# Six products for the third value block, and two moved steps, in a fused mLSTM and mixer kernel

## The chip, the cores and the metric

The kernel runs on one core of one Trainium2 chip. The metric is the device time of one execution in microseconds (us); the numbers below are medians of a few executions. A core has five engines with an instruction stream each: TensorE (PE in the profile, with its weight loads as PEld), VectorE (DVE), ScalarE (ACT), GpSimd (POOL) and SyncE (SP). The engines wait for one another through semaphores. Transfers are issued here from SyncE's and ScalarE's queues.

## The reference, cut to what matters

Three stages follow each other, with B = 2, H = 8, S = 768, D = 40 and a model width of H·D = 320.

```python
# 1: mLSTM with output gate, per head, step by step in t
m_new = max(f[t] + m, i[t])
C = exp(f[t] + m - m_new) * C + exp(i[t] - m_new) * outer(v[t], k[t])     # n likewise with k
y[t] = sigmoid(o[t]) * (C @ q[t]) / max(abs(n @ q[t]), 1)
...
# 2: mixer: over tokens (768 -> 256 -> 768), then over channels (320 -> 1536 -> 320)
u = x + transpose(relu(transpose(x) @ w_tok1) @ w_tok2)
x2 = u + relu(u @ w_ch1) @ w_ch2
...
# 3: gated projection
gate_pre = causal convolution of x2 over 5 tokens, per channel, with conv_w
out = (sigmoid(gate_pre) * (x2 @ w_val)) @ w_out
```

## The kernel before, in words

**Numbers in two parts.** TensorE multiplies float32 operands that were rounded first (`F32R`). To keep precision, a value is held as a high part (`_hi`, rounded) and a low part (`_lo`, what the rounding left), and a product is made of three: hi·hi, hi·lo and lo·hi. The width 320 is two blocks of 128 columns and one of 64. For the 64 left over the kernel uses all 128 rows: the activations repeat the 64 rows, and a "stacked" weight tile (`_st`) holds the high part of the weights in its upper 64 rows and the low part in its lower 64. Two products with it (by x_hi and by x_lo) are enough where full blocks need three. So a matrix product over the model width is 3 + 3 + 2 = 8 products (`over_model`). ScalarE writes the high parts (`make_hi`), VectorE and GpSimd subtract for the low parts (`make_lo`); `split[p]` counts when weight p is ready.

**Stage 1** works in chunks of 128 tokens: 12 units u (6 of batch 0, then 6 of batch 1). The sums of the gates over the tokens, `G_rows`, are written to DRAM (`G_dram`) and read back for each unit as a broadcast over all partitions (`G_all`, two buffers, by `G_chunk`). SyncE's queue is written out by hand: `k_chunk`, `q_chunk`, `kn_chunk` and `v_chunk` load a unit's keys, queries, keys by token and values; each waits until the unit two or three before has used the buffer. Units 0 and 1 don't need the broadcast from DRAM.

**Stages 2 and 3** run in four passes q = 0 to 3 of 384 tokens each. A pass has 13 steps i: step i makes hidden tile i (`channel_hidden`, eight products of 384 columns into one of two `shared` PSUM banks), and `channel_out` multiplies the hidden tile of two steps before into three banks `h_ps`. ScalarE takes a hidden tile's high part (`h_hi`, L868), VectorE its low part (`h_lo`, L1143), and that frees the bank. The two banks are handed out in the fixed order of `shared_bank_jobs`. Stage 3 of pass q − 1 is spread over the steps of pass q by small tables: the transposes of its x2 at steps 2 and 3 (`turn`), the convolution by VectorE at steps 3 to 8, the three value blocks at steps 8 to 10 (`value`, `VAL_AT`), the projections at steps 11 and 12 (`project`). Behind a value block d come `gated_product` (VectorE), `gated_hi` (ScalarE) and `gated_low` (VectorE), which make gv_hi and gv_lo. Batch 1 of stage 1 runs inside pass 0, and its output gate's sigmoid (`output_gate`, L714) on ScalarE at steps 0, 1 and 4 of pass 1. Passes 0 and 2 begin with the token mixing. Stage 3 of the last pass has nothing to hide behind and stands at the end (the tail); there two thirds of the convolution are VectorE taps, and one third is on TensorE with the diagonal tiles that ScalarE makes at step 10 of pass 1 (`make_diag`).

```python
LOAD_AT = {(0, 5): 2, (0, 6): 3, (1, 0): 6, (1, 4): 7, (1, 5): 8}
HI_AT = {(0, 3): 0, (0, 4): 1, (0, 6): 2, (1, 0): 5, (1, 2): 6, (1, 5): 7, (1, 6): 8}
...
    if q == 1 and i in GATE_AT:
        output_gate(1, slice(2 * GATE_AT[i], 2 * GATE_AT[i] + 2))
```

Pieces 7 and 8 are the weights of the value and of the output projection; (b, n) is chunk n of batch b. Both are loaded to the same staging buffer, so the load of piece 8 waits for both low parts of piece 7.

ScalarE evaluates Exp and Sigmoid from different tables, and a switch is an instruction of its own (ACT_TABLE_LOAD), put ahead of the first activation that needs it. `spark` is a one-column tile whose sigmoid does nothing but bring the table early at the kernel's start.

Of the kernel before, what the change touches and what calls it, by code (L numbers as in the profile page):

```python
# [39 lines left out]
P = 128  # L40
# [78 lines left out]
def build(nc, qT, kT, kn, vn, on, fg, ig, gates, tok1, tok2, ch1, ch2, val, wout, conv, ident, masks, out):  # L119
# [5 lines left out]
    with ctx:  # L125
# [60 lines left out]
        spark = early("spark", [P, 1])  # L186
# [43 lines left out]
        ident_r = sb("ident_r", [P, P], F32R)  # L230
        conv_sb = sb("conv_sb", [P, 3, KW])
# [3 lines left out]
        w_col = sb("w_col", [P, NC * B * H])  # L235
        den = sb("den", [P, H])
# [94 lines left out]
        gv_lo_ready = sem("gv_lo_ready")  # L331
        out_ready = sem("out_ready")
# [103 lines left out]
        def _(sp):  # L436
# [50 lines left out]
            def chunk(u):  # L487
                if u > 2:
                    G_chunk(u)
                k_chunk(u)  # L490
                q_chunk(u)
                if u % NC < NC - 1:
                    kn_chunk(u)
                v_chunk(u)
# [15 lines left out]
            sp.dma_start(G_dram[:, :], G_rows[:]).then_inc(G_saved, 16)  # L510
            sp.wait_ge(G_saved, 16)
            G_chunk(2)
            sp.dma_start(tok1_sb[:].rearrange("p (c e) -> p c e", e=E_TOK),
                         tok1.rearrange("(c p) e -> p c e", p=P)).then_inc(tok1_in, 16)
            for u in range(2, NU):
                chunk(u)
                if u == 3:
                    piece(sp, 0)
                if u == 4:
                    piece(sp, 1)  # L520
                if u == 5:
                    sp.dma_start(conv_sb[:], conv).then_inc(conv_in, 16)
# [32 lines left out]
        def make_lo(eng, p, which="both"):  # L555
# [15 lines left out]
            if which in (0, 1):  # L571
                (raw, hi, lo), = pairs
                half = slice(which * raw.shape[1] // 2, (which + 1) * raw.shape[1] // 2)
                eng.tensor_tensor(lo[:, half], raw[:, half], hi[:, half].bitcast(F32),  # L574
                                  ALU.subtract).then_inc(split[p], 1)
# [121 lines left out]
        def _(act):  # L697
            def make_hi(p):
# [5 lines left out]
                todo = [(raw, hi) for raw, hi, _ in pairs] + ([stacked] if stacked else [])  # L704
                for raw, hi in todo:
                    last = act.activation(hi, raw, ACT.Copy)  # L706
# [31 lines left out]
            def attention(b, n):  # L738
# [43 lines left out]
            def gated_hi(q, d):  # L782
# [3 lines left out]
                act.activation(gv_hi[:, d, :], gate[:, d, :], ACT.Copy).then_inc(gv_hi_ready, 1)  # L786

# [130 lines left out]
        def _(dve):  # L918
# [155 lines left out]
            def tap(q, d, k):  # L1074
                xt, w = x2[:, d, k:k + T], conv_sb[:, d, k:k + 1]
                if k == 0:
                    dve.wait_ge(conv_in, 16)
                    if q > 0:

                        dve.wait_ge(gv_lo_ready, 3 * q)  # L1080
                        dve.wait_ge(gv_hi_ready, 3 * q)
                    return dve.tensor_scalar(gate[:, d, :], xt, w, None, ALU.mult)
# [18 lines left out]
            def gated_low(q, d):  # L1101
                dve.wait_ge(gv_hi_ready, 3 * q + d + 1)
                dve.tensor_tensor(gv_lo[:, d, :], gate[:, d, :], gv_hi[:, d, :].bitcast(F32),
# [93 lines left out]
        def _(pe):  # L1197
# [207 lines left out]

            def value(q, d):
                ps = begin(("val", q, d))
                if d == 0:
                    pe.wait_ge(split[7], 2)
                    pe.wait_ge(x2_lo_ready, 3 * (q + 1))  # L1410
                products(ps[:, 0:T], over_model(val_hi, val_lo, val_st, tile_cols(d), x2_hi, x2_lo)
                         ).then_inc(shared_full, 1)

            def project(q, t):
                ps = begin(("out", q, t))
                if t == 0:
                    pe.wait_ge(split[8], 2)
                    pe.wait_ge(gv_lo_ready, 3 * (q + 1))
                terms = []
# [3 lines left out]
                terms += [(gv_hi[:, 2, tile_cols(t)], out_st[:]), (gv_lo[:, 2, tile_cols(t)], out_st[:])]  # L1423
# [118 lines left out]
            for o in range(3):  # L1542
                products(ps_of(("val", q, o))[:, 0:T],
                         over_model(val_hi, val_lo, val_st, tile_cols(o), x2_hi, x2_lo)).then_inc(last_full, 1)
            for d in range(3):
                w_hi, w_lo = (out_hi[:, d, :], out_lo[:, d, :]) if d < 2 else (out_st[:], None)
# [6 lines left out]
                pe.wait_ge(gv_lo_ready, 3 * q + d + 1)  # L1553
                for t in range(TT):
                    last = pe.matmul(ps_of(("out", q, t))[:, 0:DM], gv_lo[:, d, tile_cols(t)], w_hi,
# [46 lines left out]
```

## Time and profile before

| | |
|---|---|
| median of 3 runs | 274.98 us (274.62 to 275.45) |
| the profiled execution | 275.0 us, of which 273.2 us are its span, from the first to the last instruction |
| TensorE busy | 262.7 us (96%), 2046 matmuls |
| VectorE, ScalarE, GpSimd busy | 162.1, 115.7, 92.6 us |
| granted TensorE clock | 0.999 over the span |

Busy time of TensorE is modelled and matmuls overlap, so 96% doesn't mean that nothing can be gained; gaps and the spacing of starts tell more. In the rows below a time in brackets is the idle time of the engine ahead of the instruction, with what ended it.

### The profile page before, as it was taken

The page shows a single profiled execution, that of the slowest core. Times are in us where ns is not written, and L with a number is a line of the kernel's source. Part 1 is how long each engine was busy: PE and PEld are TensorE (multiplying, and loading weights), DVE is VectorE, ACT ScalarE, POOL GpSimd, SP SyncE. Part 2 cuts the span into 40 slices and gives each one's busy share as a digit, 9 for nine tenths or more (in the row PEclk, how much of TensorE's full clock was granted, in tenths as well). Part 3 has the DMA queues.
Part 4 walks back from the last instruction along what each step waited for, and adds up shares of the span by engine and source line. Part 5 has one row for each costly group of instructions (what it writes and reads, how often), then busy time and mean ns, then how long its engine had stood idle before and what let it go on. Part 6 is the DMA issues. An engine that isn't in the chain of part 4 may idle for free.

```text
span 273.2 us, 5354 instructions
## 1 busy us (share of the span) xinstructions
PE 262.7 (96%) x2046; PEld 246.3 (90%) x2046; DVE 162.1 (59%) x380; ACT 115.7 (42%) x223; POOL 92.6 (34%) x104
## 2 busy tenths in 40 slices
PE   8999888999999999989999999999999999999994
PEld 8988676788899999989999998999999999999884
DVE  5679974666855765547964225446742168743583
ACT  3664762657455325464336224322232342232632
POOL 3136898506959411285419100000040000050400
PEclk9999999999999999999999999999999999999999
DMA  7699978866833202200000010000000100000012
GB/s 215 191 289 326 321 251 274 285 176 197 265 131 123 75 2 86 74 0 1 2 0 1 30 45 0 2 0 0 2 0 24 50 0 2 1 0 1 30 45 72
DMA packets 14969, 24.53 MB, mean 90 GB/s; under 512 B 1632, under 2 KB 11072, under 8 KB 14944
## 3 DMA queue, kind: packets, MB, share of 16 engines
q1 hardware_dynamic: 10512, 17.49, 20.1%
q10 hardware_dynamic: 4432, 6.70, 7.3%
q8 instruction: 16, 0.26, 0.4%
q14 instruction: 9, 0.07, 0.1%
HBM read 22.18 MB, written 2.02 MB: 89 GB/s over the span
## 4 chain that ended last, share of the span: by engine, by line
PE 83%; DVE 5%; ACT 5%; issue 3%; POOL 3%; ACTq 0%; POOLq 0%; DVEq 0%
PE shared L1211 30%; PE h_ps L1388 23%; PE hv_ps L1230 3%; PE hv_ps L1234 3%; PE shared L1347 3%; PE s_ps L1459 2%; PE h_ps L1320 2%; PE s_ps L1320 2%; PE s_ps L1272 2%; PE h_ps L1453 2%; DVE prob L978 2%; PE shared L1286 1%; PE shared L1332 1%; PE s_ps L1262 1%; PE shared L1351 1%
## 5 line engine op out<-in xcount | busy, mean ns | idle before, releaser
L1143 DVE SCALAR_TENSOR_TENSOR h_lo<-shared,h_hi 128x384 fp32r<-128x384 f32 x48 | 26.7, 557 | 38.8 <-ACT h_hi L868 38.4
L1388 PE MATMUL h_ps<-ch_hi,h_hi 128*128 128x320 f32 x144 | 45.5, 316 | 0.0
L868 ACT ACTIVATE h_hi<-shared 128x384 fp32r<-128x384 f32 x48 | 23.4, 489 | 50.3 <-PE shared L1211 47.4
L1388 PE MATMUL h_ps<-ch_hi,h_lo 128*128 128x320 f32 x144 | 44.5, 309 | 0.0
L1388 PE MATMUL h_ps<-ch_lo,h_hi 128*128 128x320 f32 x144 | 44.3, 308 | 0.0
L1211 PE MATMUL shared<-u_hi,ch_hi 128*128 128x384 f32 x96 | 32.9, 343 | 0.1
L1211 PE MATMUL shared<-u_lo,ch_hi 128*128 128x384 f32 x96 | 32.5, 339 | 0.0
L1211 PE MATMUL shared<-u_hi,ch_lo 128*128 128x384 f32 x96 | 32.5, 338 | 0.0
L1083 DVE SCALAR_TENSOR_TENSOR gate<-x,conv_sb,gate 128x384 f32<-128x384 f32 x44 | 28.4, 655 | 2.3 <-ACT gate L900 1.2
L1388 PEld LDWEIGHTS h_ps<-ch_hi,h_hi 128*128 128x128 f32 x144 | 27.1, 188 | 0.4 <-issue 0.2
L1388 PEld LDWEIGHTS h_ps<-ch_lo,h_hi 128*128 128x128 f32 x144 | 27.1, 188 | 0.0
L1388 PEld LDWEIGHTS h_ps<-ch_hi,h_lo 128*128 128x128 f32 x144 | 27.0, 188 | 0.0
L736 ACT ACTIVATE prob<-prob 128x512 f32<-128x512 f32 x24 | 15.0, 630 | 20.2 <-DVE prob L978 20.1
L991 DVE TENSOR_TENSOR prob<-s_ps,prob 128x512 f32<-128x512 f32 x24 | 15.8, 686 | 11.2 <-PE s_ps L1272 8.0
L978 DVE SCALAR_TENSOR_TENSOR prob<-G_all,A_col,h_ps 128x128 f32<-128x128 f32 x80 | 21.6, 341 | 0.5 <-DVE y L1046 0.3
L574 POOL TENSOR_TENSOR ch_lo<-stage,ch_hi 128x640 fp32r<-128x640 f32 (+1 forms) x10 | 16.6, 1674 | 15.3 <-ACT ch_hi L706 15.3
L1211 PEld LDWEIGHTS shared<-u_hi,ch_hi 128*128 128x128 f32 x96 | 18.0, 188 | 1.0 <-DVEq L1011 0.5
L1230 PE MATMUL hv_ps<-qs,apart 128*41 128x128 f32 x160 | 16.1, 276 | 2.2 <-DVE apart L1005 1.5
L1234 PE MATMUL hv_ps<-prob,v_in 128*41 128x128 f32 x192 | 18.0, 273 | 0.0
L1211 PEld LDWEIGHTS shared<-u_hi,ch_lo 128*128 128x128 f32 x96 | 18.0, 188 | 0.0
L1211 PEld LDWEIGHTS shared<-u_lo,ch_hi 128*128 128x128 f32 x96 | 18.0, 188 | 0.0
L646 POOL COPY x<-x 128x12 f32<-128x12 f32 x2 | 0.4, 195 | 46.9 <-DVE gate L1083 46.9
(202 smaller groups left out, 577.4 us busy)
## 6 DMA issues: line engine op xcount, KB each, us to landing
G_all<-G_scratch SPq DMA_DIRECT2D x10, 512.0 KB, 4.7
v_in<-vn SPq DMA_DIRECT2D x12, 164.0 KB, 5.3
k_in<-kT SPq DMA_DIRECT2D x24, 80.0 KB
q_in<-qT SPq DMA_DIRECT2D x24, 80.0 KB
stage<-ch ACTq DMA_DIRECT2D x3, 640.0 KB, 5.2
out<-o_sb SPq DMA_DIRECT2D x12, 160.0 KB, 1.8
kn_in<-kn SPq DMA_DIRECT2D x10, 160.0 KB, 5.2
stage<-ch ACTq DMA_DIRECT2D x2, 768.0 KB, 5.3
```

Source lines behind the costliest of these rows:

```text
L574: eng.tensor_tensor(lo[:, half], raw[:, half], hi[:, half].bitcast(F32), ALU.subtract).then_inc(split[p], 1)
L736: act.activation(prob[w % 4][:], prob[w % 4][:], ACT.Exp).then_inc(exp_ready, 1)
L868: act.activation(h_hi[i % 3][:], ps_of(key)[:, 0:T], ACT.Relu).then_inc(hi_ready, 1)
L978: last = dve.scalar_tensor_tensor(out=prob[(2 * u + g) % 4][:, tile_cols(j)], in0=G, scalar=A_col[:, col:col + 1], in1=mask_sb if u <= 1 e ...
L991: dve.tensor_tensor(prob[w % 4][:], s_ps[g][:], prob[w % 4][:], ALU.mult).then_inc(prob_ready, 1)
L1083: return dve.scalar_tensor_tensor(out=gate[:, d, :], in0=xt, scalar=w, in1=gate[:, d, :], op0=ALU.mult, op1=ALU.add)
L1143: took(dve.scalar_tensor_tensor(out=h_lo[i % 3][:], in0=ps_of(key)[:, 0:T], scalar=0.0, in1=h_hi[i % 3][:].bitcast(F32), op0=ALU.max, op1= ...
L1211: last = pe.matmul(out_ap, w, x, start=(n == 0), stop=(n == len(terms) - 1))
L1230: pe.matmul(hv_ps[64 * g:64 * g + D1, tile_cols(j)], apart[v % 2][:, g, j * D1:(j + 1) * D1], qs[v % 2][:, tile_cols(j)], start=True, stop ...
L1234: last = pe.matmul(hv_ps[64 * g:64 * g + D1, tile_cols(j)], v_in[v % 3][:, g * HG + j, :], prob[(2 * v + g) % 4][:, tile_cols(j)], start=( ...
L1320: last = pe.matmul(tok_ps[b][e][:, 0:DM], a[:, w], x, start=(c == 0 and n == 0), stop=(c == NC - 1 and n == len(terms) - 1))
L1388: last = pe.matmul(h2_ps[t][:, 0:DM], a[:, tile_cols(t)], w[:, f, :], start=(f == 0 and n == 0), stop=(f == FT - 1 and n == 2))
```

## The change

It does four things.

The third value block (the 64 columns left over) is no longer computed twice in the same way. Its weight tile now holds high weights in the first 64 columns and low weights in the other 64 (`val_hi[:, :, DM:DX]`, made in place by GpSimd), so that x_hi and x_lo by that one tile make a block whose upper 64 rows are the high weights' product and whose lower 64 rows are the low weights': two products for each full block of rows in place of three, two for the stacked one, six in all (`value_products`). The stacked tile's second half is zero there.

The gate multiplies both halves. The projection of the block then needs the high output weights for both halves in its gv_hi product (`out_twice`, one more copy by ScalarE), and its gv_lo tile becomes: rows 0 to 63 the low part (VectorE, now 64 rows), rows 64 to 127 a rounded copy of the upper gate rows (ScalarE, `gv_below_ready`).

A sigmoid on `spark` is put on ScalarE at chunk 5 of batch 1, and `spark` gets a place of its own.

On SyncE the token weights and the keys and queries of unit 2 go ahead of the broadcast of unit 2.

```diff
-                if u > 2:
-                    G_chunk(u)
+                G_chunk(u)
...
             sp.dma_start(G_dram[:, :], G_rows[:]).then_inc(G_saved, 16)
+            sp.dma_start(tok1_sb[:].rearrange("p (c e) -> p c e", e=E_TOK),
+                         tok1.rearrange("(c p) e -> p c e", p=P)).then_inc(tok1_in, 16)
+            k_chunk(2)
+            q_chunk(2)
             sp.wait_ge(G_saved, 16)
             G_chunk(2)
-            sp.dma_start(tok1_sb[:].rearrange("p (c e) -> p c e", e=E_TOK),
-                         tok1.rearrange("(c p) e -> p c e", p=P)).then_inc(tok1_in, 16)
-            for u in range(2, NU):
+            kn_chunk(2)
+            v_chunk(2)
+            for u in range(3, NU):
...
+            elif which == "pairs" and PIECES[p][0] == "val":
+                raw = pairs[0][0].rearrange("p (c d) -> p c d", d=DX)
+                eng.tensor_tensor(val_hi[:, :, DM:DX], raw[:, :, DM:DX], val_hi[:, :, DM:DX].bitcast(F32), ALU.subtract)
+                eng.tensor_tensor(val_lo[:, :, 0:2 * P], raw[:, :, 0:2 * P], val_hi[:, :, 0:2 * P].bitcast(F32),
+                                  ALU.subtract).then_inc(split[p], 1)
...
+                if PIECES[p][0] == "out":
+                    todo.append((stacked[0], out_twice[:]))
...
+                if (b, n) == (1, NC - 1):
+                    act.activation(spark[:], spark[:], ACT.Sigmoid)
...
                 act.activation(gv_hi[:, d, :], gate[:, d, :], ACT.Copy).then_inc(gv_hi_ready, 1)
+                if d == 2:
+                    act.activation(gv_lo[64:P, d, :], gate[0:64, d, :], ACT.Copy).then_inc(gv_below_ready, 1)
...
+                r = slice(0, 64 if d == 2 else P)
+                dve.tensor_tensor(gv_lo[r, d, :], gate[r, d, :], gv_hi[r, d, :].bitcast(F32),
                                   ALU.subtract).then_inc(gv_lo_ready, 1)
...
+            def value_products(ps, d):
+
+                if d < 2:
+                    return products(ps[:, 0:T], over_model(val_hi, val_lo, val_st, tile_cols(d), x2_hi, x2_lo))
+                pairs = [(val_hi[:, c, 2 * P:DX], x[:, c, :]) for c in range(2) for x in (x2_hi, x2_lo)]
+                return products(ps[:, 0:T], pairs + [(val_st[:, 2 * P:DX], x[:, 2, :]) for x in (x2_hi, x2_lo)])
...
                     pe.wait_ge(gv_lo_ready, 3 * (q + 1))
+                    pe.wait_ge(gv_below_ready, q + 1)
...
-                terms += [(gv_hi[:, 2, tile_cols(t)], out_st[:]), (gv_lo[:, 2, tile_cols(t)], out_st[:])]
+                terms += [(gv_hi[:, 2, tile_cols(t)], out_twice[:]), (gv_lo[:, 2, tile_cols(t)], out_st[:])]
...
+    val_parts = stacked(wide)
+    val_parts[2, :, DM:DX] = 0.0
```

SyncE's queue behind the save of the gate sums, before (the number behind a name is that of its buffer):

```order
L510 DMA G_scratch<-G_rows 96x128 [waits G_rows_ready]
L468 DMA G_all_103<-G_scratch 128x1024 [waits G_saved]
L513 DMA tok_sb<-tok 128x6x256
L445 DMA k_in_96<-kT 40x512 [waits s_ready]
L445 DMA k_in_96<-kT 40x512
L458 DMA q_in_94<-qT 40x512 [waits s_ready]
L458 DMA q_in_94<-qT 40x512
L485 DMA kn_in_98<-kn 128x320 [waits shared_full]
L476 DMA v_in_102<-vn 128x328
```

and the same place in the changed kernel, whose line numbers are its own:

```order
L511 DMA G_scratch<-G_rows 96x128 [waits G_rows_ready]
L512 DMA tok_sb<-tok 128x6x256
L447 DMA k_in_95<-kT 40x512 [waits s_ready]
L447 DMA k_in_95<-kT 40x512
L460 DMA q_in_93<-qT 40x512 [waits s_ready]
L460 DMA q_in_93<-qT 40x512
L470 DMA G_all_102<-G_scratch 128x1024 [waits G_saved]
L487 DMA kn_in_97<-kn 128x320 [waits shared_full]
L478 DMA v_in_101<-vn 128x328
```

The broadcast G_all moved behind five issues, two of which wait for unit 0's scores (s_ready).

ScalarE from the split of the value weights to the output gate of batch 1, before:

```order
L706 ACTIVATE val_st<-stage_64 128x384
L429 DMA stage_64<-wout 128x3x320 [waits split7]
L868 ACTIVATE h_hi_88<-shared 128x384 [waits ch2_done,shared_full]
...
L706 ACTIVATE out_hi<-stage_64 128x640 [waits split5,stage_in0]
L706 ACTIVATE out_st<-stage_64 128x320
...
L868 ACTIVATE h_hi_86<-shared 128x384 [waits ch2_done,shared_full]
L714 ACT_TABLE_LOAD
L714 ACTIVATE o_sig<-o_sig 128x640 [waits o_in]
L868 ACTIVATE h_hi_87<-shared 128x384 [waits ch2_done,shared_full]
```

and in the changed kernel:

```order
L718 ACTIVATE val_st<-stage_64 128x384
L766 ACT_TABLE_LOAD
L766 ACTIVATE spark<-spark 128x1
L431 DMA stage_64<-wout 128x3x320 [waits split7]
L884 ACTIVATE h_hi_87<-shared 128x384 [waits ch2_done,shared_full]
...
L718 ACTIVATE out_hi<-stage_64 128x640 [waits split5,stage_in0]
L718 ACTIVATE out_st<-stage_64 128x320
L718 ACTIVATE out_twice<-stage_64 128x320
...
L884 ACTIVATE h_hi_85<-shared 128x384 [waits ch2_done,shared_full]
L726 ACTIVATE o_sig<-o_sig 128x640 [waits o_in]
```

The table load and the sigmoid on spark now stand ahead of the load of the output weights, and none is left ahead of o_sig.

## Rows read from the trace of the kernel before

**Rows 1.** The page's first line: span, instructions.

```profile
span 273.2 us, 5354 instructions
```

**Rows 2.** Waits of PE from 115 to 270 us: total us, times, longest.

```profile
PE shared L1403 <- DVE h_lo L1143: 0.7, 1, 0.7
PE shared L1538 <- ACT o_sb L793: 0.4, 1, 0.4
PE shared L1347 <- ACT a_hi L804: 0.2, 1, 0.2
```

**Rows 3.** Timeline of ACT at the start of pass 1: start, us, what.

```profile
119.01 1.28 ACT L714 ACT_TABLE_LOAD   x1
120.31 0.74 ACT L714 ACTIVATE o_sig<-o_sig 128x640 f32<-128x640 f32 x1
120.95 0.47 ACT L868 ACTIVATE h_hi<-shared 128x384 fp32r<-128x384 f32 x1
```

**Rows 4.** Timeline of DVE there.

```profile
121.46 0.56 DVE L1143 SCALAR_TENSOR_TENSOR h_lo<-shared,h_hi 128x384 fp32r<-128x384 f32 x1 [1.87 <-ACT h_hi L868]
```

**Rows 5.** Timeline of PE there: last products of hidden tiles 1 and 2, transpose.

```profile
119.52 0.34 PE L1211 MATMUL shared<-u_lo,ch_st 128*128 128x384 f32 x1
...
120.98 0.34 PE L1211 MATMUL shared<-u_lo,ch_st 128*128 128x384 f32 x1
122.07 0.55 PE L1403 MATMUL shared<-ident_r,h 128*128 128x128 f32 x3 [0.75 <-DVE h_lo L1143]
```

**Rows 6.** Timeline of ACT in the last steps of pass 0.

```profile
107.88 0.51 ACT L706 ACTIVATE val_st<-stage 128x384 fp32r<-128x384 f32 x1
...
111.30 0.49 ACT L868 ACTIVATE h_hi<-shared 128x384 fp32r<-128x384 f32 x1 [2.91 <-DVE val_st L569]
...
114.69 0.46 ACT L706 ACTIVATE out_st<-stage 128x320 fp32r<-128x320 f32 x1
```

**Rows 7.** Timeline of PE in pass 1: third value block, next block, first projection.

```profile
147.68 0.33 PE L1211 MATMUL shared<-x_hi,val_hi 128*128 128x384 f32 x1
...
149.07 0.31 PE L1388 MATMUL h_ps<-ch_hi,h_hi 128*128 128x320 f32 x1
...
151.80 0.31 PE L1211 MATMUL shared<-out_hi,gv_hi 128*128 128x320 f32 x1
```

**Rows 8.** Timeline of ACT there.

```profile
148.27 1.57 ACT L779 ACTIVATE diag<-ident_r,conv_sb 128x128 f32<-128x128 f32 x5
...
152.00 0.49 ACT L868 ACTIVATE h_hi<-shared 128x384 fp32r<-128x384 f32 x1 [1.61 <-PE shared L1211]
```

**Rows 9.** Timeline of DVE there.

```profile
150.42 0.95 DVE L1103 TENSOR_TENSOR gv_lo<-gate,gv_hi 128x384 fp32r<-128x384 f32 x1 [0.59 <-ACT gv_hi L786]
```

**Rows 10.** Timeline of all engines in the tail, third gated block.

```profile
267.67 0.53 ACT L786 ACTIVATE gv_hi<-gate 128x384 fp32r<-128x384 f32 x1 [1.09 <-DVE gate L1099]
...
268.23 0.56 DVE L1103 TENSOR_TENSOR gv_lo<-gate,gv_hi 128x384 fp32r<-128x384 f32 x1 [0.59 <-ACT gv_hi L786]
...
269.01 0.48 PEld L1555 LDWEIGHTS h_ps<-out_st,gv_lo 128*128 128x128 f32 x3
269.16 0.60 PE L1555 MATMUL h_ps<-out_st,gv_lo 128*128 128x320 f32 x3
```

**Rows 11.** Timeline of POOL in pass 1.

```profile
145.57 5.39 POOL L683 TENSOR_TENSOR y_lo<-y,y_hi 128x320 fp32r<-128x320 f32 x6
```

**Rows 12.** Timeline of all engines from 0 to 30 us; SPq: a DMA's issue.

```profile
11.16 1.95 PE L1262 MATMUL s_ps<-q_in,k_in 128*128 128x128 f32 x16
...
12.68 0.33 SPq L468 DMA_DIRECT2D G_all<-G_scratch  x1
...
13.53 1.79 SPq L445 DMA_DIRECT2D k_in<-kT  x2
...
21.36 2.15 DVE L978 SCALAR_TENSOR_TENSOR prob<-G_all,A_col,h_ps 128x128 f32<-128x128 f32 x8
```

**Rows 13.** The line of the broadcasts, L468: from issue to landing.

```profile
DMA to landing us min/median/max: 3.4/4.7/7.6
```

More of the change, by code:

```diff
@@ L185, in build @@
         ones = early("ones", [P, P])
-        spark = early("spark", [P, 1])
         tri, mask_sb = masks_sb[:, 0:P], masks_sb[:, P:2 * P]
@@ L230, in build @@
         ident_r = sb("ident_r", [P, P], F32R)
+        out_twice = sb("out_twice", [P, DM], F32R)
         conv_sb = sb("conv_sb", [P, 3, KW])
@@ L235, in build @@
         w_col = sb("w_col", [P, NC * B * H])
+        spark = sb("spark", [P, 1])
         den = sb("den", [P, H])
@@ L331, in build @@
         gv_lo_ready = sem("gv_lo_ready")
+        gv_below_ready = sem("gv_below_ready")
         out_ready = sem("out_ready")
@@ L1081, in tap @@
                         dve.wait_ge(gv_hi_ready, 3 * q)
+                        if d == 2:
+                            dve.wait_ge(gv_below_ready, q)
                     return dve.tensor_scalar(gate[:, d, :], xt, w, None, ALU.mult)
@@ L1102, in gated_low @@
                 dve.wait_ge(gv_hi_ready, 3 * q + d + 1)
-                dve.tensor_tensor(gv_lo[:, d, :], gate[:, d, :], gv_hi[:, d, :].bitcast(F32),
+                r = slice(0, 64 if d == 2 else P)
+                dve.tensor_tensor(gv_lo[r, d, :], gate[r, d, :], gv_hi[r, d, :].bitcast(F32),
                                   ALU.subtract).then_inc(gv_lo_ready, 1)
@@ L1410, in value @@
                     pe.wait_ge(x2_lo_ready, 3 * (q + 1))
-                products(ps[:, 0:T], over_model(val_hi, val_lo, val_st, tile_cols(d), x2_hi, x2_lo)
-                         ).then_inc(shared_full, 1)
+                value_products(ps, d).then_inc(shared_full, 1)
             def project(q, t):
@@ L1542, in _ @@
             for o in range(3):
-                products(ps_of(("val", q, o))[:, 0:T],
-                         over_model(val_hi, val_lo, val_st, tile_cols(o), x2_hi, x2_lo)).then_inc(last_full, 1)
+                value_products(ps_of(("val", q, o)), o).then_inc(last_full, 1)
             for d in range(3):
-                w_hi, w_lo = (out_hi[:, d, :], out_lo[:, d, :]) if d < 2 else (out_st[:], None)
+                w_hi, w_lo = (out_hi[:, d, :], out_lo[:, d, :]) if d < 2 else (out_twice[:], None)
                 pe.wait_ge(gv_hi_ready, 3 * q + d + 1)
@@ L1553, in _ @@
                 pe.wait_ge(gv_lo_ready, 3 * q + d + 1)
+                if d == 2:
+                    pe.wait_ge(gv_below_ready, q + 1)
                 for t in range(TT):
-                    last = pe.matmul(ps_of(("out", q, t))[:, 0:DM], gv_lo[:, d, tile_cols(t)], w_hi,
+                    last = pe.matmul(ps_of(("out", q, t))[:, 0:DM], gv_lo[:, d, tile_cols(t)],
+                                     w_hi if d < 2 else out_st[:],
                                      start=False, stop=(d == 2))
@@ L1588 @@
         "tok1": moe_w_tok1, "tok2": moe_w_tok2, "ch1": stacked(moe_w_ch1), "ch2": moe_w_ch2,
-        "val": stacked(wide), "wout": stacked(moe2_w_out),
+        "val": val_parts, "wout": stacked(moe2_w_out),
         "conv": taps.reshape(KW, 3, P).transpose(2, 1, 0),
```

## The prediction

> **What bounds the kernel now.** I read the page's head first, then TensorE's waits, then the timelines where a wait or an edit lies. The profiled execution took 275.0 us, the median of the runs is 274.98, so its 273.2 us of span [rows 1] plus 1.8 us around it stands for the median. From 115 us on TensorE has three waits, of 0.7, 0.4 and 0.2 us [rows 2]; everything else there is products back to back. So from pass 1 to the end a product removed from TensorE is time removed, unless one of those waits, or a new one, takes it.
>
> The 0.7 us wait is worth following. ScalarE loads an activation table at 119.01 for 1.28 us, then makes one third of the output gate's sigmoid at 120.31, and only at 120.95 takes the high part of hidden tile 1 [rows 3]. VectorE's low part follows at 121.46 for 0.56 us [rows 4]. TensorE has started the last product of tile 2 at 120.98 and then stands until 122.07, when the first transpose for pass 0's x2 gets its PSUM bank [rows 5]. The bank was free 0.05 us before (121.46 + 0.56 = 122.02). Before 115 us the kernel is a chain over all engines, and the edits there are judged by deadlines instead.
>
> **The table load.** It moves, with a one-column sigmoid on `spark`, to just behind the splits of the value weights on ScalarE. There ScalarE ends val_st at 107.88 + 0.51 = 108.39 and starts its next arithmetic at 111.30 after 2.91 us of idleness [rows 6]. Load and spark take 1.28 us plus at most the 0.46 us of a 320-column copy [rows 6]: over by 110.13. What is queued behind is the load of the output weights, which waits for the value split in any case, and that idleness includes it. I cost the new place at nothing; if the cover went, 1.3 us would fall on hidden tile 11.
>
> At the old place the load goes. The sigmoid then runs 119.01 to 119.75. The last product of tile 1 starts at 119.52 [rows 5] and lasts 0.34 us, so the high part can start at about 119.90, in place of 120.95. It lasts 0.47 us [rows 3]; with 0.04 us to VectorE (120.95 + 0.47 to 121.46), 0.56 us of low part and 0.05 us back, the bank is free to TensorE at 121.02. TensorE would want it at 120.98 + 0.17 = 121.15. The whole stand of 122.07 − 121.15 = **0.92 us** goes. The second third of the sigmoid also sits in front of tile 2's high part, but tile 2 is needed one channel block later.
>
> **Six products for eight.** In pass 1 the eight products of the third value block start at 147.68 and the next work at 149.07 [rows 7]: 1.39 / 8 = 0.174 us each, two of them 0.347 us. Four blocks are computed. Three lie inside passes 1 to 3, where no wait stands near them [rows 2]; they are worth 3 × 0.347 = **1.04 us** at the start.
>
> Pass 1 gives a little back. Its projection starts at 151.80 and would start at 151.45. It needs the low part of the third gated block, and that does not come earlier with the value block: ScalarE's high part stands behind five diagonal tiles that end at 148.27 + 1.57 = 149.84 [rows 8], and these hang on hidden tile 10. VectorE's low part therefore still ends at 150.42 + 0.95 = 151.37 [rows 9]. With 0.05 us to TensorE and 0.15 us from weight load to product (269.01 to 269.16 [rows 10]) the projection starts at 151.57: **0.12 us** of the gain is lost. The other two passes have no diagonal tiles.
>
> That low part takes 0.95 us where the tail's takes 0.56 [rows 9, 10]; GpSimd is making the last of six y_lo tiles, which end at 145.57 + 5.39 = 150.96 [rows 11]. In the changed kernel the low part has half the rows and the same columns, and I cost it the same 0.95. The Trainium skill (SBUF — State Buffer, "Who interferes with whom") says that a VectorE instruction with two SBUF inputs and a GpSimd one that reads SBUF shut each other out, the later one until the first has ended. The trace agrees with it by those 0.39 us; what it would make of the sum at its worst is among the rivals.
>
> The new ScalarE copy (64 rows, 384 columns) has the columns of the high part, 0.53 us [rows 10], which I take. In the passes it fills ScalarE's idle 1.61 us ahead of the next hidden tile [rows 8]. It runs beside VectorE's half and ends no later, as both start behind the high part.
>
> **The tail.** The fourth block is off TensorE's path only in part. The high part of the third gated block is made at 267.67 and the low part from 268.23 to 268.79, behind VectorE's taps, not behind TensorE. Without the two products TensorE would reach the low part's product at 269.16 − 0.35 = 268.81; the operand allows a weight load at 268.84 and a product at 268.99 [rows 10]. The gain is **0.17 us**, between 0.10 and 0.35. The copy for the lower rows ends at 267.67 + 0.53 + 0.53 = 268.73 at the latest, still ahead.
>
> **Further edits off the path.** out_twice adds 0.46 us to ScalarE in pass 0's last step, and the counter that releases the output weights' low parts comes that much later; what hides it is TensorE's last two channel blocks of that pass, for which ScalarE and VectorE wait anyway. Without that cover it would cost its 0.46 us. GpSimd's split of the value weights becomes two instructions over 640 columns in place of one over 768; a second start and 128 columns less about cancel, and both ends lie inside the same 2.91 us.
>
> **Unit 2's loads.** SyncE now issues the token weights right behind the save of the gate sums, then keys and queries of unit 2, and the broadcast of the sums (G_all of unit 2) only then. It moved past five issues. Keys wait for unit 0's scores, which end at 11.16 + 1.95 = 13.11; four issues at 0.33 each bring the broadcast to 14.5, or to 15.6 if the pair of key loads takes 1.79 again, in place of 12.68 [rows 12]. Ten broadcasts landed 3.4 to 7.6 us after their issue, median 4.7 [rows 13]. So it lands between 17.9 and 23.2; I take 14.5 + 4.7 plus part of the stall, about 20. The first user that cannot wait is VectorE at 21.36 [rows 12]. I cost it at nothing: the chain holds no transfer there, and there is nothing to gain either. The bound is 23.2 − 21.36 = 1.8 us lost. The unit's kn and value tiles, queued behind the broadcast, are used a little later than it.
>
> **Sum.** 0.92 + 1.04 − 0.12 + 0.17 = 2.01 us; 275.0 − 2.0 = **273.0 us**.
>
> **The rivals.**
> The table's stall stays: the bank is late for another reason, the sigmoid itself, or the next bank is, which VectorE leaves only with the first tile of x2. Then 0.92 is not earned: 273.9 us. Against it stands the releaser in the row, VectorE's low part. Chance 0.12.
>
> The six products do not do what they should: projections wait for the new copy or for a low part, and three blocks' 0.92 us net is given back: 274.0 us. A milder form is one whole y_lo of 5.39 / 6 = 0.90 us [rows 11] ahead of the low part in place of 0.39, which gives 0.5 us back: 273.5. GpSimd is at work there in one pass alone, and the shift keeps both engines' places. (That whole wait is what the Trainium skill's rule in SBUF — State Buffer allows at its worst.) Chance 0.06 for both.
>
> The broadcast is late, but lands by 24.2: up to the price of the gain plus 0.8 us, most likely the 1.8 us bound and less: 273.0 to 274.8 us. Chance 0.07.
>
> Slower: the same place, past that point. The kernel is slower than before by over 0.3% when the broadcast lands after 21.36 + 2.0 + 0.8 = 24.2, which is 8.6 us after an issue at 15.6 and one microsecond more than any took. At 25.0 the loss is 3.6 us and the time 276.6. For it: 1,088 KB (128 × 6 × 256 and four times 40 × 512 values of 4 bytes) are now issued ahead. Against it: the token weights go out where SyncE before stood waiting for the save, at a time when the queue runs empty. Chance 0.04. The Trainium skill (DMA: Bandwidth & Descriptors, "Queues, rings and completion order") says that a DMA engine takes one queue's descriptors in ring order. By that rule all 1,088 KB pass before the broadcast; no row above shows it.
>
> **How the numbers follow.** My case has 0.71, with its own range 272.5 to 273.6 us (tail 0.10 to 0.35, stall 0.8 to 0.92, run-to-run ±0.3). The range 272.3 to 274.2 takes in everything at its best (0.92 + 4 × 0.347 = 2.31 us, less 0.4 of run-to-run) and the first two rivals; it leaves out the late broadcast's upper half and the slow case. 0.3% is 0.8 us, about what a measurement of this kernel can tell from no change; 274.2 is that border. Faster: 0.71 + 0.09 of the first rival + 0.03 + 0.04 = 0.87. Same: 0.03 + 0.03 + 0.03 = 0.09. Slower: 0.04.
>
> **What the changed profile would show.** A table load at about 108.4 on ScalarE and none in pass 1; the transpose's wait gone from TensorE's list; 1.04 us where the value block took 1.39; a wait of about 0.1 us ahead of the first projection of pass 1 and none in the later ones; the low part's product of the tail about 0.2 us behind TensorE's readiness; VectorE's exponents of unit 2 at an unchanged 21.4. I am wrong if those exponents wait for a transfer, if the transpose still waits over 0.3 us, or if TensorE shows new waits at the projections.

## The result, and the profile after

The changed kernel took 272.67 us (median of four runs, 271.84 to 273.06) beside 275.06 us for the kernel before, measured with it (274.62 to 275.45): ratio 0.9898, 95% interval 0.9872 to 0.9925. Its second and third measurement, each beside new runs of the kernel before, gave 0.9924 (0.9897 to 0.9952) and 0.9888 (0.9864 to 0.9912). All 17 runs of it have the median 273.00 and the mean 272.7; 86 runs of the kernel before have 275.21 and 275.5. So it is 2.2 to 2.8 us faster where 2.0 were forecast; by the first ratio 272.2 us against the 274.98 of before, 0.1 us below the range. The interval of that ratio (271.5 to 272.9 us) reaches into the range and the median of all 17 runs is the forecast's own 273.0, so that these four runs fell below it is in part scatter; that there is a further gain is shown below. One run of all, of the six products alone, took 279.07 us at a granted clock of 0.987 and is left out as slow.

The profiled execution gained less than the medians: a span of 271.3 us where [rows 1] have 273.2, so 1.9 us, and that is the forecast's sum almost term by term. The list of TensorE's waits from 115 us on (total us, times, longest) has lost its first line [rows 2]:

```profile
PE shared L1564 <- ACT o_sb L809: 0.4, 1, 0.4
PE shared L1366 <- ACT a_hi L820: 0.2, 1, 0.2
```

The timeline of the changed kernel, at the places of [rows 3] to [rows 11] (start us, us, what; ACT is ScalarE, DVE VectorE, POOL GpSimd):

```profile
108.33 0.51 ACT L718 ACTIVATE val_st<-stage 128x384 fp32r<-128x384 f32 x1
108.86 1.28 ACT L766 ACT_TABLE_LOAD   x1
110.16 0.20 ACT L766 ACTIVATE spark<-spark 128x1 f32<-128x1 f32 x1
111.09 0.37 ACTq L431 DMA_DIRECT2D stage<-wout  x1
111.56 0.49 ACT L884 ACTIVATE h_hi<-shared 128x384 fp32r<-128x384 f32 x1 [1.21 <-POOL val_lo L584]
...
118.95 0.73 ACT L726 ACTIVATE o_sig<-o_sig 128x640 f32<-128x640 f32 x1
119.95 0.49 ACT L884 ACTIVATE h_hi<-shared 128x384 fp32r<-128x384 f32 x1 [0.27 <-PE shared L1230]
120.48 0.56 DVE L1162 SCALAR_TENSOR_TENSOR h_lo<-shared,h_hi 128x384 fp32r<-128x384 f32 x1 [0.83 <-ACT h_hi L884]
121.05 0.34 PE L1230 MATMUL shared<-u_lo,ch_st 128*128 128x384 f32 x1
121.22 0.49 PE L1422 MATMUL shared<-ident_r,h 128*128 128x128 f32 x3
...
144.65 5.39 POOL L693 TENSOR_TENSOR y_lo<-y,y_hi 128x320 fp32r<-128x320 f32 x6
146.76 0.33 PE L1230 MATMUL shared<-x_hi,val_hi 128*128 128x384 f32 x1
...
147.80 0.31 PE L1407 MATMUL h_ps<-ch_hi,h_hi 128*128 128x320 f32 x1
...
148.81 0.51 ACT L800 ACTIVATE gv_hi<-gate 128x384 fp32r<-128x384 f32 x1
149.35 1.09 DVE L1122 TENSOR_TENSOR gv_lo<-gate,gv_hi 64x384 fp32r<-64x384 f32 x1 [0.80 <-ACT gv_hi L800]
150.35 0.34 PE L1230 MATMUL shared<-u_lo,ch_st 128*128 128x384 f32 x1
150.71 0.38 PE L1230 MATMUL shared<-out_hi,gv_hi 128*128 128x320 f32 x1
...
265.92 0.53 ACT L800 ACTIVATE gv_hi<-gate 128x384 fp32r<-128x384 f32 x1 [1.09 <-DVE gate L1117]
266.48 0.55 DVE L1122 TENSOR_TENSOR gv_lo<-gate,gv_hi 64x384 fp32r<-64x384 f32 x1 [0.59 <-ACT gv_hi L800]
267.14 0.68 PE L1582 MATMUL h_ps<-out_st,gv_lo 128*128 128x320 f32 x3
```

Four things are to be seen. The table load stands behind val_st, and ScalarE is still idle for 1.21 us before its next tile, where it had 2.91 us [rows 6]: the cover held. The transpose follows its product by 0.17 us, without a wait. The third value block takes 147.80 − 146.76 = 1.04 us where it took 1.39 [rows 7]. And the low part of the third gated block takes 1.09 us with half the rows, where it took 0.95 us [rows 9]; the projection comes 0.36 us behind the product ahead of it, where the kernel before has 0.18.

Starts of the same work on TensorE in both profiled executions show where the 1.9 us came from:

| place | before | after | difference |
|---|---|---|---|
| first transpose in pass 1 | 122.07 | 121.22 | −0.85 |
| third value block, pass 1 | 147.68 | 146.76 | −0.92 |
| what follows it | 149.07 | 147.80 | −1.27 |
| first projection, pass 1 | 151.80 | 150.71 | −1.09 |
| third value block, pass 2 | 203.84 | 202.85 | −0.99 |
| what follows it | 205.22 | 203.89 | −1.33 |
| third value block, pass 3 | 245.28 | 243.87 | −1.41 |
| what follows it | 246.66 | 244.91 | −1.75 |
| what follows the tail's block | 266.08 | 264.01 | −2.07 |
| last low part's products | 269.16 | 267.14 | −2.02 |

At 21 us this execution shows nothing: VectorE's exponents of unit 2 start at 21.45 in place of 21.36 [rows 12], and neither TensorE nor VectorE waits for a transfer. (ScalarE, whose decay tile is the first reader of unit 2's broadcast, starts it at 19.59 after 0.44 us of waiting for it; before it was at 18.96, without a wait.) But that is one execution.

### The profile page after: what moved, and what is told of

Read it like the earlier page. It is cut to its first block, busy times and chain, and to the rows that moved or that the text cites. A ratio compares the mean times of both kernels' runs of the same rounds, so it can differ in the third digit from the quotient of the medians.

```text
span 271.3 us, 5351 instructions
## 1 busy us (share of the span) xinstructions
PE 261.6 (96%) x2038; PEld 245.0 (90%) x2038; DVE 161.1 (59%) x380; ACT 118.1 (44%) x229; POOL 92.8 (34%) x105
## 3 DMA queue, kind: packets, MB, share of 16 engines
HBM read 22.18 MB, written 2.02 MB: 89 GB/s over the span
## 4 chain that ended last, share of the span: by engine, by line
PE 84%; DVE 5%; ACT 4%; issue 3%; POOL 3%; ACTq 0%; POOLq 0%; DVEq 0%
PE shared L1230 31%; PE h_ps L1407 23%; PE hv_ps L1249 3%; PE hv_ps L1253 3%; PE shared L1366 3%; PE s_ps L1485 2%; PE h_ps L1339 2%; PE h_ps L1479 2%; PE s_ps L1339 2%; PE s_ps L1291 2%; DVE prob L994 2%; PE shared L1305 1%; PE shared L1351 1%; PE s_ps L1281 1%; PE shared L1370 1%
## 5 line engine op out<-in xcount | busy, mean ns | idle before, releaser
L1007 DVE TENSOR_TENSOR prob<-s_ps,prob 128x512 f32<-128x512 f32 x24 | 15.7, 686 | 11.5 <-PE s_ps L1291 8.0
```

The costliest lines, as they stand in the source:

```text
L1007: dve.tensor_tensor(prob[w % 4][:], s_ps[g][:], prob[w % 4][:], ALU.mult).then_inc(prob_ready, 1)
```

## The experiments

Each run is shown with its edit against the changed kernel or the kernel before, what was expected, and what came. "A", "B" and so on are the theories as the expectations name them.

**The whole change again, and it without the new order of unit 2's loads** (the changed kernel unaltered; then the changed kernel with this):

```diff
-                G_chunk(u)
+                if u > 2:
+                    G_chunk(u)
...
             sp.dma_start(G_dram[:, :], G_rows[:]).then_inc(G_saved, 16)
+            sp.wait_ge(G_saved, 16)
+            G_chunk(2)
             sp.dma_start(tok1_sb[:].rearrange("p (c e) -> p c e", e=E_TOK),
                          tok1.rearrange("(c p) e -> p c e", p=P)).then_inc(tok1_in, 16)
-            k_chunk(2)
-            q_chunk(2)
-            sp.wait_ge(G_saved, 16)
-            G_chunk(2)
-            kn_chunk(2)
-            v_chunk(2)
-            for u in range(3, NU):
+            for u in range(2, NU):
```

> The changed kernel once more, unaltered. Theory A (the forecast's sum: 0.9 us from the table load, 1.1 us net from the products, nothing from unit 2's loads; what the runs show beyond 2.0 us is scatter between executions): median 272.7 to 273.1 us, ratio to the kernel before 0.991 to 0.993. Theory B (the reordered loads give a further 0.4 to 0.7 us in most executions, though not in the one profiled): median 272.2 to 272.6, ratio 0.988 to 0.990.

> The changed kernel with SyncE's order of unit 2's loads as before. Theory A: as the whole change within 0.2 us, so 273.0 us, and nothing moves in the profile before 115 us. Theory B: 0.4 to 0.7 us slower than the whole change, ratio to the kernel before 0.992 to 0.993 where the whole change has 0.988 to 0.990.

Measured: 273.18 us (0.9924, 0.9897 to 0.9952) and 273.42 us (0.9941, 0.9919 to 0.9964). The medians, 0.24 us apart, are near theory A, the means are 0.5 us apart, and the profile does not fit it. The old order's execution has a wait that the profile of the kernel before does not have: unit 2's scores stand 1.56 us for their queries. TensorE's timeline of the kernel before, then of the run without the new order:

```profile
21.46 0.39 PE L1234 MATMUL hv_ps<-prob,v_in 128*41 128x128 f32 x4
21.78 2.05 PE L1262 MATMUL s_ps<-q_in,k_in 128*128 128x128 f32 x16
```

```profile
21.33 0.39 PE L1250 MATMUL hv_ps<-prob,v_in 128*41 128x128 f32 x4
23.28 2.05 PE L1278 MATMUL s_ps<-q_in,k_in 128*128 128x128 f32 x16 [1.56 <-DMA q_in<-qT]
```

**The table load alone, and the new order alone**, each put into the kernel before (the table load's edit, without the lines that give `spark` its own place; the new order's is that of the change):

```diff
+                if (b, n) == (1, NC - 1):
+                    act.activation(spark[:], spark[:], ACT.Sigmoid)
```

> The kernel before with the one-column sigmoid behind the value weights' splits alone. Theory A: the wait ahead of pass 0's first transpose goes, 0.9 us, so 274.1 us, ratio 0.9967, and every TensorE product behind it is 0.9 us earlier. First rival (the bank is late for another reason, or the next bank is): under 0.3 us, 274.7 to 275.0, and TensorE still waits over 0.3 us at that transpose or at the next.

> The kernel before with SyncE's new order of unit 2's loads alone. Theory A: 275.0 us, ratio 0.999 to 1.001, VectorE's exponents of unit 2 at 21.4 us as before. Theory B: 274.3 to 274.6 us, ratio 0.9975 to 0.9985. The third rival (the broadcast of the gate sums late): slower, up to 1.8 us, with those exponents later than 21.4 us.

The table load alone: 274.27 us, 0.9966 (0.9945 to 0.9987), and the transpose's wait is gone from TensorE's list. The first rival of the forecast falls. The new order alone: 274.37 us, 0.9976 (0.995 to 1.0002): as theory B has it, though the interval reaches 1. Its profile, with a span of 274.5 us, is among the longest of its twelve runs, and VectorE's exponents of unit 2 start at 22.75 us in it, as the third rival has it. But they are late by what came ahead of the broadcast: unit 0's scores start 1.09 us later than in [rows 12] (12.25 for 11.16), unit 1's 1.38 us (18.10 for 16.72), the exponents 1.39 us, and they wait for no transfer.

**The six products alone**, in the kernel before:

> The kernel before with the six products alone (with out_twice, gv_below and the value weights' two-instruction split), the table load at its old place and unit 2's loads in the old order. By the forecast's sum 1.09 us: 274.0 to 274.2 where the kernel before has 275.1 to 275.3, ratio 0.996; in the profile 0.35 us at each of the four value blocks, of which 0.1 to 0.2 us are given back at pass 1's first projection and 0.15 at the tail's last products. Second rival (the new copies or low parts hold the projections): under 0.5 us, with waits of TensorE ahead of the projections of passes 2 and 3.

274.29 us (eleven runs), 0.9967 (0.9933 to 1.0000). In its profile the transpose still waits 0.7 us, and no other wait of TensorE stands on the list from 115 us on but the two of before. Against the kernel before TensorE is 0.88 us behind at the start of pass 1's third value block (148.56 for 147.68; it had waited for unit 2's loads, below) and 0.24 us ahead at the last low part's products (268.92 for 269.16): 1.12 us for the products, where 1.09 were forecast. The second rival falls too.

**The diagonal tiles elsewhere.** They were taken to be what makes the low part late in pass 1.

```diff
-                    if (q, i) == (1, DIAG_AT):
+                    if (q, i) == (2, 4):
                         make_diag()
```

> The changed kernel with the diagonal tiles made in pass 2's step 4 in place of pass 1's step 10. If they are what holds pass 1's third high part, that starts about 0.2 us earlier, behind VectorE's gated tile, the projection's wait of 0.2 us goes, and TensorE is 0.1 to 0.2 us earlier from there to the end: 0.999 to 1.000 of the changed kernel. If the low part beside GpSimd is what holds it, nothing moves.

272.47 us, 0.9889 (0.9851 to 0.9926), and in the profile the projection did not move: it starts 3.94 us behind the start of the third value block (145.72), where the changed kernel has 3.95. Its timeline:

```profile
143.61 5.39 POOL L693 TENSOR_TENSOR y_lo<-y,y_hi 128x320 fp32r<-128x320 f32 x6
...
147.55 0.53 ACT L800 ACTIVATE gv_hi<-gate 128x384 fp32r<-128x384 f32 x1 [1.14 <-DVE gate L1117]
148.11 1.30 DVE L1122 TENSOR_TENSOR gv_lo<-gate,gv_hi 64x384 fp32r<-64x384 f32 x1 [0.59 <-ACT gv_hi L800]
149.31 0.34 PE L1230 MATMUL shared<-u_lo,ch_st 128*128 128x384 f32 x1
149.66 0.39 PE L1230 MATMUL shared<-out_hi,gv_hi 128*128 128x320 f32 x1
```

The high part now follows VectorE's gated tile and the low part starts early, but it takes 1.30 us and ends at 149.41, which is 0.41 us behind GpSimd's last y_lo tile (143.61 + 5.39 = 149.00). In the changed kernel it ends at 150.44, 0.40 behind 150.04; in the kernel before at 151.37, 0.41 behind 150.96 [rows 9, 11]. So it is in all 15 profiles in which GpSimd's tiles are not held: 0.40 or 0.41 us behind the end of the last y_lo tile, whenever the low part starts.

**The last y_lo tile held back**, alone and with the diagonal tiles moved too:

```diff
                         pool.wait_ge(y_hi_ready, c + 1)
+                        if c == NC - 1:
+                            pool.wait_ge(gv_lo_ready, 3)
```

> The changed kernel with the last of GpSimd's six y_lo tiles held until pass 0's third low part is done. Three profiles have that low part end 0.41 to 0.42 us behind the end of GpSimd's last y_lo tile, whenever it started. If GpSimd's tile holds it: it now takes 0.41 to 0.56 us, the projection of pass 1 starts 0.2 us earlier against the product ahead of it, without a wait, and 0.1 to 0.2 us stay to the end: 272.7 us. If it is the diagonal tiles ahead of the high part, the low part still ends by its start plus 1.1 us and nothing is gained.

> The last y_lo tile held as in the run of that alone, and the diagonal tiles in pass 2's step 4 too. The high part starts 0.2 us earlier, the low part is done 0.8 us before the projection wants it; time as with the y_lo tile alone, 272.7 us, 0.1 to 0.2 us under the changed kernel in the profile's sum; no new wait in pass 2.

> The changed kernel with the last y_lo tile held until pass 0's third low part is done, for the comparison in one call: by its profile 0.2 us under the changed kernel from pass 1's projection on, so 272.5 to 272.9 us; the 0.9 us between the medians of separate calls would then be scatter.

271.98 us (0.9853, 0.9823 to 0.9884), 272.41 (0.9861, 0.9829 to 0.9893) and, alone once more, 272.34 (0.9883, 0.9858 to 0.9908). The timeline of the first:

```profile
149.16 0.55 DVE L1124 TENSOR_TENSOR gv_lo<-gate,gv_hi 64x384 fp32r<-64x384 f32 x1 [0.80 <-ACT gv_hi L802]
149.86 0.87 POOL L695 TENSOR_TENSOR y_lo<-y,y_hi 128x320 fp32r<-128x320 f32 x1 [0.85 <-DVE gv_lo L1124]
150.16 0.33 PE L1232 MATMUL shared<-u_lo,ch_st 128*128 128x384 f32 x1
150.34 0.31 PE L1232 MATMUL shared<-out_hi,gv_hi 128*128 128x320 f32 x1
```

The low part takes 0.55 us, as in the tail, and the projection follows the product ahead of it by 0.18 us in place of 0.36. So 0.18 us are won there, and 0.3 us by pass 2: from the start of pass 1's third value block to that of pass 2's the kernel before takes 56.16 us, the changed kernel 56.09, this one 55.79, and 55.82 with the diagonal tiles moved too. With those moved alone (e6) it is 56.07. The medians can't show that: measured together, the changed kernel had 272.24 and this one 272.34.

**Which load is in whose way.** Five further orders of SyncE's issues, in the changed kernel. "save", "wait" are the save of the gate sums and the wait for it, G, k, q, kn, v the loads of unit 2, tok1 the token weights (768 KB). The changed kernel has save, tok1, k, q, wait, G, kn, v; the kernel before save, wait, G, tok1, k, q, kn, v.

```
e7_tok_first:   save, tok1, wait, G, k, q, kn, v
e8_kq_first:    save, k, q, wait, G, tok1, kn, v
e10_tok_behind: save, wait, G, k, q, tok1, kn, v
e11_kq_late:    save, tok1, wait, G, kn, v, k, q
e13_tok_last:   save, wait, G, k, q, kn, v, tok1
```

> The changed kernel with unit 2's keys and queries behind the broadcast again, the token weights still ahead of it. Theory C (new, from the four runs so far: in executions in which the first phase runs early, the queries of unit 2 land after TensorE wants them, by 0.7 and 1.6 us in two profiles of the old order; the new order brings them 4 to 6 us earlier; worth 0.7 us in the mean): the queries pass 512 KB in place of 1,280 KB, land by 21 us, no wait at unit 2's scores, time as the whole change, 272.9 us within 0.3. Rival (the loads' order is worth nothing and the difference between executions is only the clock's rise): the same time too, but then the old order has it as well.

> The changed kernel with the token weights behind the broadcast, keys and queries of unit 2 still ahead of it. Theory C: queries land before 19 us, no wait at unit 2's scores, 272.9 us within 0.3. If it is the token weights' use of the empty queue between 9.7 and 13 us that gives the gain, then as the old order: 273.5 to 273.7 us.

> The changed kernel with SyncE's old order (wait for the save, broadcast, keys and queries of unit 2), only the token weights moved from ahead of the keys to behind the queries. Theory C: the queries pass 512 KB in place of 1,280 KB, land some 2 us earlier than in the old order, no wait of over 0.3 us at unit 2's scores, time as the whole change: 272.9 us within 0.3. If what counts is that loads are issued ahead of the wait for the save: a wait as in the old order, 273.5 to 273.7 us.

> The changed kernel with unit 2's keys and queries behind the broadcast, the kn and the value tile: the suspected wait brought back on purpose. Theory C: the queries land at about 22 to 24 us, TensorE waits 0.5 to 2.5 us for them at unit 2's scores and the time is 273.5 to 274.8 us. If the queries' landing bounds nothing: 272.9 us.

> The changed kernel with SyncE's old order (wait for the save, broadcast, keys, queries, kn, values of unit 2), only the token weights moved behind all of unit 2's tiles. Theory D (768 KB of token weights ahead of any of unit 2's tiles make that tile late; which loads stand before the wait for the save does not matter): no wait of TensorE for the queries nor of GpSimd for the value tile, time as the whole change. If issuing something ahead of the wait for the save is what counts: as the old order, 0.5 to 0.8 us slower.

Medians: 272.77 us (0.9905, 0.9873 to 0.9937), 272.74 (0.9909, 0.988 to 0.9938), 273.25 (0.9918, 0.989 to 0.9946), 272.82 (0.9879, 0.9848 to 0.991) and 272.93 (0.992, 0.9893 to 0.9947). These differ by too little; the profiles decide. e7, e8, e11 and e13 show no wait of TensorE's products for unit 2's queries nor of GpSimd for its values (in e11 a weight load stands 0.28 us for the queries). e11 was meant to bring the wait back and did not, so theory C, that it matters whether keys and queries pass the broadcast, was wrong: behind the broadcast, kn and the values they still come in time. The token weights are out of the way there: issued at 8.45 us, they have landed at 15.7. In e10, where the token weights stand behind the queries but ahead of the values, the wait has moved to the values, which GpSimd weighs (its timeline):

```profile
23.35 0.73 POOL L608 TENSOR_TENSOR wv<-v_in,w_col 128x328 f32<-128x328 f32 x1 [0.72 <-DMA v_in<-vn]
```

e13 has the old order with the token weights last, nothing issued ahead of the wait for the save, and no wait. That is theory D, that 768 KB ahead of any of unit 2's tiles make that tile late, but e8 limits it: there too the token weights stand ahead of kn and the values, and GpSimd does not wait. In e8 they are issued at 13.92 us and land at 19.9, in e10 at 15.99 and 22.4. In the changed kernel and the other runs that issue them ahead of the wait for the save they land at 15.2 to 16.7, and no tile of unit 2 comes too late for TensorE or GpSimd. So what counts is when they have passed, and not their place in the queue alone. The Trainium skill (DMA: Bandwidth & Descriptors, "Queues, rings and completion order") has a DMA engine take one queue's descriptors in ring order; e10 and e13 agree with it, since no tile of unit 2 that stands ahead of the token weights keeps TensorE or GpSimd waiting there.

**The two orders side by side once more:**

> The changed kernel, unaltered, for the comparison in one call: 272.7 to 273.1 us.

> The changed kernel with the old order of unit 2's loads, for the comparison in one call. Theory D: 0.5 to 0.8 us slower than the changed kernel, and where its first phase runs early a wait for unit 2's queries or value tile in the profile. If the order is worth nothing: within 0.2 us.

272.24 us (0.9888, 0.9864 to 0.9912) with the new order and 273.31 us (0.9927, 0.9899 to 0.9955) with the old one. In the old order's profile both waits stand together (timelines of TensorE and GpSimd):

```profile
24.01 2.05 PE L1278 MATMUL s_ps<-q_in,k_in 128*128 128x128 f32 x16 [2.66 <-DMA q_in<-qT]
...
24.94 0.74 POOL L605 TENSOR_TENSOR wv<-v_in,w_col 128x328 f32<-128x328 f32 x1 [2.65 <-DMA v_in<-vn]
```

and with the new order the same scores start without one:

```profile
21.25 2.05 PE L1281 MATMUL s_ps<-q_in,k_in 128*128 128x128 f32 x16
```

**Why one execution has the wait and another not.** The start of the program differs between executions. TensorE's sixteen products for the gate sums, in the changed kernel's first profile and in that of e14_again:

```profile
8.74 2.68 PE L1479 MATMUL h_ps<-masks_sb,g_col 128*128 128x128 f32 x16
```

```profile
7.46 1.98 PE L1479 MATMUL h_ps<-masks_sb,g_col 128*128 128x128 f32 x16
```

In six profiles they start at 8.74 to 8.82 us (a late start), in twelve at 7.46 to 7.85 (an early one). The loads do not move with them: SyncE issues unit 0's keys at 2.50 us in every profile, and in the twelve with an early start unit 0's scores stand 0.35 to 1.51 us for their own queries, in the six others not at all.

An early start in the old order brings TensorE to unit 2's scores hardly sooner: it is ready for them at 21.35 to 22.08 us in the four profiles, at 21.78 in the kernel before. It is the transfers that are later. The save, issued at 8.1 to 8.5 us, lands 5.2 to 5.7 us after its issue, where the kernel before, with its issue at 9.30, has 3.4. The broadcast waits for the save and everything queued behind it follows: SyncE issues it at 13.57 to 14.22 us, where [rows 12] have 12.68. In e5_no_loads:

```profile
13.59 0.33 SPq L470 DMA_DIRECT2D G_all<-G_scratch  x1
13.96 0.44 SPq L515 DMA_DIRECT2D tok_sb<-tok  x1
14.44 0.85 SPq L447 DMA_DIRECT2D k_in<-kT  x2
15.34 1.08 SPq L460 DMA_DIRECT2D q_in<-qT  x2
```

Unit 2's values land at 22.9 to 24.9 us in these four, at 21.9 in the kernel before, where GpSimd wants them at 22.74.

| order of loads | profiles with an early start | of these with a wait for unit 2's tiles |
|---|---|---|
| old (e2, e3, e5, e15) | 4 | 4: TensorE 0.65, 0.74, 1.56, 2.66 us |
| token weights first or last, or keys and queries ahead (e1, e6, e7, e8, e9, e11, e13, e14) | 8 | 0 (e11: a weight load, 0.28 us) |

That the old order with a late start does without a wait rests on one profile, the kernel before's; e10, with the token weights ahead of kn and the values, started late and waited for the values.

A wait at unit 2 is lost to the end: with the other two edits in, the time from the start of unit 2's scores to the end of the span is 249.1 to 249.5 us in twelve of fourteen profiles (249.8 in e11, 250.3 in e10, whose wait comes just behind). The spans are 272.4 and 273.2 us in the old order with an early start (e5, e15), 271.0 to 271.3 in the new order with a late start (after, e12, e16), and 270.1 to 271.4 in the eight. So an early start is worth up to 1.2 us in the new order, and in the old one it ended in a loss.

## Why the prediction came out as it did

**The table load: right.** 0.92 us forecast; the transpose moved by 0.85 and the products behind by 0.9, and alone the edit is worth 0.9 us of median (275.13 to 274.27). The load stands at 108.86, its cover stayed.

**Six products: right.** 0.35 us at each block. GpSimd's split in two instructions takes 0.84 + 1.27 us where one took 1.84, so it did not quite cancel; ScalarE's idle stretch took it in. No new wait stands at the projections of passes 2 and 3.

**Pass 1's give-back: right in kind, too small, and for another reason.** 0.12 us were forecast; from −1.27 behind the block to −0.99 at pass 2's block it is 0.28. The step that failed is "In the changed kernel the low part has half the rows and the same columns, and I cost it the same 0.95": it took 1.09, since it is not a duration but a stand until GpSimd's tile ends, and it grew as the start moved forward. The diagonal tiles, named as the cause there, were not: moving them left the projection where it was, holding the y_lo tile won all of it back (55.79 us from block to block, 0.37 less than before, where two products are 0.35). That GpSimd's tile holds the low part is shown by this. The rule that the forecast took from the Trainium skill (SBUF — State Buffer, "Who interferes with whom") for a mild rival is one that gives such a hold: two SBUF inputs on VectorE shut out by a GpSimd instruction that reads SBUF, until it ends. The rows agree with it by 15 ends 0.40 to 0.41 us behind GpSimd's; no run tells this reason for the hold from another.

**The tail: right.** 0.17 us forecast; −1.75 before and −2.02 at the last low part, −1.9 at the end.

**Unit 2's loads: wrong.** The step that failed is "I cost it at nothing: the chain holds no transfer there, and there is nothing to gain either." The profile of before was read rightly, but it was one execution, with a late start and a save that landed 3.4 us after its issue. In the four of the old order with an early start TensorE waits 0.65 to 2.66 us for unit 2's queries and GpSimd 0.6 to 2.65 us for its values, and the new order takes that off. In the means of all runs it is worth 0.8 us (273.55 us for 18 runs of the old order with the other edits, 272.71 for 17 runs of the new one; standard error of each 0.2), and 0.3 us in their medians. Measured side by side the medians differ by 0.2 us (e1, e5) and 1.1 us (e14, e15), and alone in the kernel before the new order brought 0.8 (275.13 to 274.37). The other terms are borne out by the runs of the old order: 275.5 − 273.55 = 1.9 us where 2.01 were forecast. So the order is the part of the gain beyond the forecast, and why the forecast held for the profiled execution, which started late, and not for the ratio. The feared rival, a late broadcast, cost nothing. No profile shows VectorE's exponents waiting for it. ScalarE does wait for it, 0.23 to 0.97 us in eight of the eleven profiles that issue loads ahead of it, but from unit 1's scores to unit 2's TensorE takes 5.07 us with the longest of these waits (e14) and with none (e8), and from there to the end 249.4 to 249.5 us in both.

Open is why a start is early or late: TensorE's pace differs, as the last section shows, but the granted clock reads 1.00 in both, though sixteen equal products take 2.68 us in one and 1.98 in the other. How often each occurs in unprofiled runs was not measured either, so the size of the order's worth stays between 0.2 and 1.1 us. Why the save takes longer to land in an execution with an early start no run shows either.

The changed kernel with the last y_lo tile held is the best version found: 0.2 to 0.3 us less in the profile, below what the timing can tell.

## What to carry to other kernels

One profile is one execution. Where a transfer lands shortly ahead of its use, price the wait that an execution in which it lands later would have, and read two or three profiles before writing "nothing to gain". When a large load is not needed soon, it belongs behind the small ones that are, or into a stretch in which the queue stands empty; between the two no difference clear of scatter was measured here.

An instruction of VectorE that takes longer than its twin elsewhere may be standing, not working: compare its end with that of GpSimd's instruction beside it before blaming what is queued ahead of it. Such time is won by moving GpSimd's instruction, not by an earlier start.

## What was not expected of the hardware

The same first products of TensorE, in the same program, ran at two paces. The groups of TensorE at 8.8 to 9.8 us (line, shapes, count, busy us and mean ns), first of the changed kernel's first profile, then of e14_again:

```profile
L1479 PE MATMUL h_ps<-masks_sb,g_col 128*128 128x128 f32 x5 | 1.3, 432 | 0.0
```

```profile
L1479 PE MATMUL h_ps<-masks_sb,g_col 128*128 128x128 f32 x6 | 0.8, 275 | 0.0
```

In the timelines they start 0.21 us apart in the first and 0.11 in the second, a factor of two, as between TensorE's two levels of 1.2 and 2.4 GHz. This pace is what makes the start late or early: from the twelve products that follow the first eighteen to the sixteen of the gate sums, TensorE takes 3.58 us in the first (5.16 to 8.74) and 2.38 in the second (5.08 to 7.46). The moment of the change differs by some 8 us: in e11_kq_late TensorE's eleven products from 2.68 us on already take 1.98 us where the changed kernel's first profile has 2.55, and in e4_loads unit 0's scores, at 12.25 us, still take 2.24 where [rows 12] have 1.95. The Trainium skill (TensorE: Matmul & The Clock Gate, "Part 1: The HAM clock gate") says that the rise is not tied to the kernel's start; the runs agree in that it moves, but that it is the clock is inferred from the pace alone, since the profile's granted clock reads 1.00 in both, and no run here shows why the moment differs by so much.

VectorE's stand behind GpSimd appears in the timeline as a longer instruction (0.55, 0.95, 1.09, 1.30 us for the same 384 columns), not as idle time, so no list of waits names it.
